# The last tile of a fused recurrence and MLP: order of the closing matmuls, layout of token halves and split of the last stores

**Profile.** How to read it: one execution, slowest core, us unless ns; L and a number is a source line. 1 busy time by engine, 2 the same in 40 slices (tenths; PEclk the granted TensorE clock), 3 DMA queues, 4 the chain that set the end, 5 groups by cost and what they waited for, 6 DMA issues and landing times.

```text
span 1011.6 us, 12907 instructions
## 1 busy us (share of the span) xinstructions
PE 995.0 (98%) x4372; PEld 818.8 (81%) x4372; DVE 806.3 (80%) x1149; ACT 730.1 (72%) x1230; POOL 221.3 (22%) x154
## 2 busy tenths in 40 slices
PE   7999999999999999999999999999999999999997
PEld 6877888788788888878878878887887887888886
DVE  6897898888788788788778878878878877887765
ACT  5767777777777777777777777777777777777665
POOL 2488033104013111211300301311121040131000
PEclk9999999999999999999999999999999999999999
DMA  7202011102101010110110210011011021000001
GB/s 244 79 23 79 22 34 51 60 1 63 42 22 37 27 63 22 42 63 15 49 50 13 63 42 21 23 41 63 21 42 63 2 62 42 1 1 34 9 1 42
DMA packets 13522, 42.38 MB, mean 42 GB/s; under 512 B 1424, under 2 KB 2192, under 8 KB 13456
## 3 DMA queue, kind: packets, MB, share of 16 engines
q1 hardware_dynamic: 13456, 41.56, 12.2%
HBM read 29.10 MB, written 12.45 MB: 41 GB/s over the span
## 4 chain that ended last, share of the span: by engine, by line
PE 87%; DVE 4%; issue 3%; ACT 3%; POOL 1%; DMA 0%; SPq 0%; ACTq 0%; DVEq 0%; POOLq 0%
PE y_ps L947 15%; PE y_ps L948 14%; PE y_ps L949 14%; PE x_ps L929 8%; PE x_ps L930 7%; PE x_ps L931 7%; PE v_ps L931 4%; PE v_ps L930 4%; PE v_ps L929 4%; PE z_ps L929 2%; PE z_ps L930 2%; PE z_ps L931 2%; PE y_ps L911 1%; PE y_ps L913 1%; PE y_ps L912 1%
## 5 line engine op out<-in xcount | busy, mean ns | idle before, releaser
L732 DVE TENSOR_TENSOR g_lo<-g,g_hi 128x512 fp32r<-128x512 f32 (+1 forms) x352 | 271.1, 770 | 42.1 <-ACT g_hi L508 41.3
L947 PE MATMUL y_ps<-g_hi,w_out_hi 128*128 128x512 f32 (+1 forms) x704 | 275.6, 392 | 1.7 <-DVE g_lo L732 1.6
L948 PE MATMUL y_ps<-g_lo,w_out_hi 128*128 128x512 f32 (+1 forms) x704 | 273.5, 388 | 0.0
L949 PE MATMUL y_ps<-g_hi,w_out_lo 128*128 128x512 f32 (+1 forms) x704 | 273.5, 388 | 0.0
L508 ACT CAST g_hi<-g 128x512 fp32r<-128x512 f32 (+1 forms) x352 | 209.1, 620 | 14.4 <-DVE g L727 13.7
L947 PEld LDWEIGHTS y_ps<-g_hi,w_out_hi 128*128 128x128 f32 x704 | 132.1, 188 | 35.3 <-ACT y_sb L518 6.9
L949 PEld LDWEIGHTS y_ps<-g_hi,w_out_lo 128*128 128x128 f32 x704 | 132.1, 188 | 27.0
L948 PEld LDWEIGHTS y_ps<-g_lo,w_out_hi 128*128 128x128 f32 x704 | 132.2, 188 | 26.0
L499 ACT ACTIVATE g<-v_ps,half 128x512 f32<-128x512 f32 (+1 forms) x88 | 60.5, 687 | 58.3 <-DVE v_ps L722 58.3
L499 ACT ACTIVATE g<-z_ps,half 128x512 f32<-128x512 f32 (+1 forms) x88 | 60.4, 687 | 57.5 <-DVE z_ps L710 56.3
L716 DVE TENSOR_TENSOR h_sb<-v_ps,h_sb 128x512 f32<-128x512 f32 (+1 forms) x88 | 60.5, 688 | 43.4 <-PE v_ps L931 43.2
(11 more groups left out here) (153 smaller groups left out, 1866.6 us busy)
## 6 DMA issues: line engine op xcount, KB each, us to landing
z_sb<-in_z SPq DMA_DIRECT2D x21, 512.0 KB, 3.6
x_sb<-in_x SPq DMA_DIRECT2D x21, 512.0 KB, 4.5
out_y<-y_sb SPq DMA_DIRECT2D x9, 1024.0 KB, 4.2
w_out_raw<-in_w_out SPq DMA_DIRECT2D x8, 256.0 KB, 7.4
w_in_raw<-in_w_in SPq DMA_DIRECT2D x6, 256.0 KB, 6.7
out_y<-y_sb SPq DMA_DIRECT2D x3, 512.0 KB, 2.6
z_sb<-in_z SPq DMA_DIRECT2D x2, 480.0 KB, 4.1
x_sb<-in_x SPq DMA_DIRECT2D x2, 480.0 KB, 4.1
```

What stands on the lines that cost most here:

```text
L732: nc.vector.tensor_tensor(g_lo[:, u, 0:n], g[:, u, 0:n], g_hi[:, u, 0:n].bitcast(F32), ALU.subtract).then_inc(g_lo_ready[u], 1)
L947: nc.tensor.matmul(out, w_out_hi[:, f, at], g_hi[:, u, 0:n], start=opens, stop=False)
L948: nc.tensor.matmul(out, w_out_hi[:, f, at], g_lo[:, u, 0:n], start=False, stop=False)
L949: return nc.tensor.matmul(out, w_out_lo[:, f, at], g_hi[:, u, 0:n], start=False, stop=closes)
```

**Old kernel.**

| what | value |
| --- | --- |
| median of 3 runs | 1014.78 us (1013.46 to 1014.96) |
| the profiled execution, its own time | 1013.79 us |
| its span in the profile | 1011.6 us |
| TensorE (PE) busy | 995.0 us, 98% |
| VectorE (DVE) busy | 806.3 us, 80% |
| ScalarE (ACT) busy | 730.1 us, 72% |
| granted TensorE clock | 0.998 |
| the last two stores, 512 KB each, rows of 4,096 bytes, issue to landing | 2.6 us median |
| the head's second store, 512 KB, rows of 2,048 bytes, issue to landing | 3.0 us |

**Computes.**

```python
sig = 1.0 / (1.0 + np.exp(-f_logit))
f = lower_bound + (1.0 - lower_bound) * sig
for t in range(S):
    h = f[:, t] * h + (1.0 - f[:, t]) * x[:, t]
    y[:, t] = h
h = y.reshape(B * S, D) @ w_in
g = h * np.clip(h + 3.0, 0.0, 6.0) / 6.0
out = g @ w_out
```

**Modification.** In the last tile the two halves of the tokens are contiguous (512 tokens each) and no longer interleaved in runs of 4. The last block's down matmuls go in the order C11, C22, C12, C21, each for both output halves `d`; before it was C11, C21 for each `d`, and then C22, C12 for each `d`. ACT alone copies all four banks, SECOND first. SyncE issues three stores (512 KB for the SECOND half, then 256 KB for each `d` of the FIRST half) where it issued two of 512 KB.

```diff
+        def run(t):
+            return RUN if t < TILES - 1 else half_span(t)
+
-        def runs(row, h, n):
-            return row[:, 0:2 * n].rearrange("p (r h e) -> p r h e", h=2, e=RUN)[:, :, h, :]
+        def runs(row, h, t):
+            return row[:, 0:2 * half_span(t)].rearrange("p (r h e) -> p r h e", h=2, e=run(t))[:, :, h, :]
-        def packed(row, n):
-            return row[:, 0:n].rearrange("p (r e) -> p r e", e=RUN)
+        def packed(row, t):
+            return row[:, 0:half_span(t)].rearrange("p (r e) -> p r e", e=run(t))
...
                 else:
-                    for d in range(K):
-                        sp.wait_ge(y_copied[FIRST], K * t + d + 1)
-                        sp.wait_ge(y_tail_copied[d], d + 1)
-                        sp.dma_start(tokens_of(y, t)[:, d], y_sb[:, d, 0:n]).then_inc(y_tail_stored, 16)
+                    sp.wait_ge(y_copied[SECOND], K * (t + 1))
+                    sp.dma_start(tokens_of(y, t)[:, :, n:2 * n], y_sb[:, :, n:2 * n]).then_inc(y_tail_stored, 16)
+                    sp.wait_ge(y_copied[FIRST], K * t + 1)
+                    sp.dma_start(tokens_of(y, t)[:, 0, 0:n], y_sb[:, 0, 0:n]).then_inc(y_tail_stored, 16)
+                    sp.wait_ge(y_copied[FIRST], K * (t + 1))
+                    sp.dma_start(tokens_of(y, t)[:, 1, 0:n], y_sb[:, 1, 0:n]).then_inc(y_tail_stored, 16)
...
-            for d in range(K):
-                act.wait_ge(down_done[C21], K * LAST + 1 + d)
-                act.wait_ge(y_stored, 16 * t)
-                nc.scalar.copy(runs(y_sb[:, d], FIRST, n), packed(y_ps[:, FIRST, d], n)).then_inc(y_copied[FIRST], 1)
-            act.wait_ge(y_tail_ready, 1)
-            nc.scalar.copy(runs(y_sb[:, 0], SECOND, n), packed(y_ps[:, SECOND, 0], n)).then_inc(y_tail_copied[0], 1)
-            act.wait_ge(y_tail_ready, 2)
-            nc.scalar.copy(runs(y_sb[:, 1], SECOND, n)[:, 0:n // (2 * RUN)],
-                           packed(y_ps[:, SECOND, 1], n)[:, 0:n // (2 * RUN)]).then_inc(y_tail_copied[1], 1)
+            for h, d in ((SECOND, 0), (SECOND, 1), (FIRST, 0), (FIRST, 1)):
+                copy_y(TILES - 1, h, d)
...
-            dve.wait_ge(y_tail_ready, 2)
-            dve.wait_ge(y_tail_copied[1], 1)
-            nc.vector.tensor_copy(runs(y_sb[:, 1], SECOND, n)[:, n // (2 * RUN):n // RUN],
-                                  packed(y_ps[:, SECOND, 1], n)[:, n // (2 * RUN):n // RUN]
-                                  ).then_inc(y_tail_copied[1], 1)
...
-            for d in range(K):
-                down(LAST, C11, d)
-                down(LAST, C21, d).then_inc(down_done[C21], 1)
-            for d in range(K):
-                down(LAST, C22, d)
-                down(LAST, C12, d).then_inc(y_tail_ready, 1)
+            for u in (C11, C22, C12, C21):
+                for d in range(K):
+                    down(LAST, u, d).then_inc(down_done[u], 1)
```

More of the change, by code:

```diff
@@ L155, in build @@
         y_copied = [sem(f"y_copied{h}") for h in range(2)]
-        y_tail_ready = sem("y_tail_ready")
-        y_tail_copied = [sem(f"y_tail_copied{d}") for d in range(K)]
         y_stored = sem("y_stored")
@@ L191, in head_bank, with state_half, source_of @@
             return (x_ps[:, 0, 0:n], x_ps[:, 1, 0:n], z_ps[:, 0:n], v_ps[:, 0:n])[s]
-        def runs(row, h, n):
-            return row[:, 0:2 * n].rearrange("p (r h e) -> p r h e", h=2, e=RUN)[:, :, h, :]
-        def packed(row, n):
-            return row[:, 0:n].rearrange("p (r e) -> p r e", e=RUN)
-        def state_half(k, h, n):
-            return runs(x_sb[:, k], h, n)
-        def source_of(o, n):
+        def run(t):
[4 more added lines that the diff above has]
+            return row[:, 0:half_span(t)].rearrange("p (r e) -> p r e", e=run(t))
+        def state_half(k, h, t):
+            return runs(x_sb[:, k], h, t)
+        def source_of(o, t):
             if o == A11_B11:
-                return state_half(0, FIRST, n)
+                return state_half(0, FIRST, t)
             if o == A12_B21:
-                return state_half(1, FIRST, n)
+                return state_half(1, FIRST, t)
             if o == S4_B22:
-                return state_half(1, SECOND, n)
-            return packed({S1_T1: t_a, S2_T2: t_b, S3_T3: t_c, A22_T4: t_a}[o], n)
+                return state_half(1, SECOND, t)
+            return packed({S1_T1: t_a, S2_T2: t_b, S3_T3: t_c, A22_T4: t_a}[o], t)
         def pair(j):
@@ L288, in _ @@
                     load_next(t + 2)
-                n = 2 * half_span(t)
+                n = half_span(t)
                 if t < TILES - 1:
@@ L292, in _ @@
                     sp.wait_ge(y_copied[SECOND], K * (t + 1))
-                    sp.dma_start(tokens_of(y, t), y_sb[:, :, 0:n]).then_inc(y_stored, 16)
+                    sp.dma_start(tokens_of(y, t), y_sb[:, :, 0:2 * n]).then_inc(y_stored, 16)
                 else:
-                    for d in range(K):
-                        sp.wait_ge(y_copied[FIRST], K * t + d + 1)
-                        sp.wait_ge(y_tail_copied[d], d + 1)
-                        sp.dma_start(tokens_of(y, t)[:, d], y_sb[:, d, 0:n]).then_inc(y_tail_stored, 16)
+                    sp.wait_ge(y_copied[SECOND], K * (t + 1))
[4 more added lines that the diff above has]
+                    sp.dma_start(tokens_of(y, t)[:, 1, 0:n], y_sb[:, 1, 0:n]).then_inc(y_tail_stored, 16)
             sp.wait_ge(y_stored, 16 * (TILES - 1))
-            sp.wait_ge(y_tail_stored, 16 * K)
+            sp.wait_ge(y_tail_stored, 16 * 3)
         @block.gpsimd
@@ L355, in rest_of_op @@
                 pool.wait_ge(op_hi_ready[o], t + 1)
-                nc.gpsimd.tensor_tensor(packed(operand_lo(t, o), n), source_of(o, n),
-                                        packed(operand_hi(t, o), n).bitcast(F32),
+                nc.gpsimd.tensor_tensor(packed(operand_lo(t, o), t), source_of(o, t),
+                                        packed(operand_hi(t, o), t).bitcast(F32),
                                         ALU.subtract).then_inc(op_ready[o], 1)
@@ L364, in make_t1 @@
                     pool.wait_ge(op_ready[A22_T4], t)
-                nc.gpsimd.tensor_tensor(packed(t_a, n), state_half(0, SECOND, n), state_half(0, FIRST, n),
+                nc.gpsimd.tensor_tensor(packed(t_a, t), state_half(0, SECOND, t), state_half(0, FIRST, t),
                                         ALU.subtract).then_inc(t1_ready, 1)
@@ L373, in make_t2 @@
                     pool.wait_ge(op_ready[S2_T2], t)
-                nc.gpsimd.tensor_tensor(packed(t_b, n), state_half(1, SECOND, n), packed(t_a, n),
+                nc.gpsimd.tensor_tensor(packed(t_b, t), state_half(1, SECOND, t), packed(t_a, t),
                                         ALU.subtract).then_inc(t2_ready, 1)
@@ L380, in make_t3 @@
                     pool.wait_ge(op_ready[S3_T3], t)
-                nc.gpsimd.tensor_tensor(packed(t_c, n), state_half(1, SECOND, n), state_half(0, SECOND, n),
+                nc.gpsimd.tensor_tensor(packed(t_c, t), state_half(1, SECOND, t), state_half(0, SECOND, t),
                                         ALU.subtract).then_inc(t3_ready, 1)
@@ L387, in make_t4 @@
                 pool.wait_ge(op_ready[S1_T1], t + 1)
-                nc.gpsimd.tensor_tensor(packed(t_a, n), state_half(1, FIRST, n), packed(t_b, n),
+                nc.gpsimd.tensor_tensor(packed(t_a, t), state_half(1, FIRST, t), packed(t_b, t),
                                         ALU.subtract).then_inc(t4_ready, 1)
@@ L467, in round_op @@
                     act.wait_ge(t4_ready, t + 1)
-                nc.scalar.copy(packed(operand_hi(t, o), n), source_of(o, n)).then_inc(op_hi_ready[o], 1)
+                nc.scalar.copy(packed(operand_hi(t, o), t), source_of(o, t)).then_inc(op_hi_ready[o], 1)
             def make_gate(t, k):
@@ L517, in copy_y @@
                     act.wait_ge(y_stored, 16 * t)
-                nc.scalar.copy(runs(y_sb[:, d], h, n), packed(y_ps[:, h, d], n)).then_inc(y_copied[h], 1)
+                nc.scalar.copy(runs(y_sb[:, d], h, t), packed(y_ps[:, h, d], t)).then_inc(y_copied[h], 1)
             def head_sig(i):
@@ L667, in _ @@
             round_g(LAST, C21, half_span(TILES - 1))
-            t, n = TILES - 1, half_span(TILES - 1)
-            for d in range(K):
-                act.wait_ge(down_done[C21], K * LAST + 1 + d)
-                act.wait_ge(y_stored, 16 * t)
-                nc.scalar.copy(runs(y_sb[:, d], FIRST, n), packed(y_ps[:, FIRST, d], n)).then_inc(y_copied[FIRST], 1)
-            act.wait_ge(y_tail_ready, 1)
-            nc.scalar.copy(runs(y_sb[:, 0], SECOND, n), packed(y_ps[:, SECOND, 0], n)).then_inc(y_tail_copied[0], 1)
-            act.wait_ge(y_tail_ready, 2)
-            nc.scalar.copy(runs(y_sb[:, 1], SECOND, n)[:, 0:n // (2 * RUN)],
-                           packed(y_ps[:, SECOND, 1], n)[:, 0:n // (2 * RUN)]).then_inc(y_tail_copied[1], 1)
+            for h, d in ((SECOND, 0), (SECOND, 1), (FIRST, 0), (FIRST, 1)):
```

(7 more changed lines are left out.)

**After the run.** New time over old: 0.997, so close to no change.

The changed kernel takes 1011.36 us (median of 8 runs, 1011.14 to 1011.75), the kernel before in the same session 1014.61 us (8 runs, 1013.46 to 1015.37). The ratio is 0.997, with a 95% interval of 0.9959 to 0.9981: faster by 0.3%, or 3.25 us between the medians, and the interval spans 1.9 to 4.2 us. In a second session the same pair stood at 1011.41 us (9 runs) and 1013.87 us (31 runs), a ratio of 0.9975 (0.9965 to 0.9985), or 2.46 us.

A forecast was written before the change was run, and what follows sets the result against it. TensorE was taken to bound the kernel near its end. Its last group would end 2.0 us earlier and the copies 2.2; with store queueing, 2.1 us (between 1.8 and 2.4) was taken off, giving 1012.7 us, range 1011.6 to 1013.9.

The forecast's parts named there:

- The main cause: Last block's down matmuls: TensorE idles 1.57 us for C21's low part; reordering removes this, ending the last group 2.0 us earlier.
- ACT's single copy: Last bank's copy after TensorE ends: one ACT copy of 0.59 us where two half copies and a handover took 0.89.
- The queue takes some back: Final stores: two of 256 KB queue behind the large one, so data ends 1.8 us earlier; 2.4 if the queue keeps up.
- Short rows drain at half the rate: Rival, final three stores: draining takes 5.2 us from 1006.1, giving 1015.5 us; slower by over 0.2% had chance 0.02.
- the level that the gain was subtracted from: Whole kernel's starting time: 1014.78 us, a median of three runs of the kernel before, from which 2.1 us was taken.
- The sum for the tail: From the last block's first C11 product to the end: 2.1 us less, taken between 1.8 and 2.4.

**Why the prediction was right about the mechanism and too slow in its number.**

The prediction gave 1012.7 us, 1011.6 to 1013.9; the measured median was 1011.36 us, just below that range.

**The main cause, right.** TensorE waited 1.57 us for the low part of C21, which VectorE makes last, while C22, whose inputs were ready, stood behind it in its program. With C21 moved to the end, the wait is gone, and with it the slow first matmul after the wait (0.51 us, its successor 0.34 us behind it where the others follow at 0.23). TensorE ended 1.92 us earlier, counted from the last block's first C11 product; 2.0 was forecast. With this order alone, and ACT copying all banks, the kernel took 1012.22 us against 1013.87: 1.65 us, the larger part of what the whole change gave in the same session (2.46 us).

**ACT's single copy, right.** The forecast was 0.59 us in place of 0.89 for the last bank. From the end of TensorE to the end of the last copy it was 0.61 us with ACT copying alone, in the old order and in the new, and 0.91 before.

**The queue takes some back, right.** The forecast was that the early copies would find the large store still ahead of them. Measured: the last data ended 1.9 us earlier (forecast 1.8 with the stores queued and 2.4 without; the 2.1 taken between the two had no row behind it), while the copies ended 2.2 us earlier. A store of 256 KB landed in 2.0 us where the queue was free, and in 2.9 to 3.0 us in the changed kernel. The layout, the three stores and ACT's copies without the new order gave 1.12 us (1012.75 us); with the new order and ACT's copies in place, the layout and the stores add only 0.35 us in the tail.

**Short rows drain at half the rate, the rival for a slower end, did not happen.** 1 MB in rows of 2,048 bytes flowed in 2.7 us, about 390 GB/s; with the new order and rows of 4,096 bytes the same 1 MB took 2.5 us, about 420 GB/s. The Trainium skill, "DMA: Bandwidth & Descriptors", section "Specifications", puts the shortest transfer at full rate at 512 bytes; the two sizes here lie above it, and neither trace shows a rate anywhere near half.

**The step that failed: the level that the gain was subtracted from.** The sum for the tail was 2.1 us, and the traces have 2.0. The prediction took it from 1014.78 us, a median of three runs that lay between 1013.46 and 1014.96, and so put everything ahead of the tail at the level of that median. The changed kernel was not found at that level: it came out 3.25 us below the kernel before in the first session (1011.36 against 1014.61) and 2.46 us below it in the second (1011.41 against 1013.87). From the 1013.87 us of 31 runs, the same sum gives 1011.8 us, inside the range and 0.4 us above the measured time; from the fastest of the three runs that the prediction had, 1013.46, it gives 1011.4. The range began at 1011.6, so it did not allow for a changed kernel whose start is as early as in that fastest run.

What moves the level is the start. The last block's first C11 product started between 999.41 and 1000.75 us in six traces, with the tail the same within 0.1 us for each kernel traced twice. The spread is there within the first 56 us: ACT's first gate operation on the first tile started between 54.66 and 56.09, and from there to the last block all six traces agree within 0.25 us. VectorE's first operation on the first load had waited 1.90 us for it in one trace and 2.71 us in another, of kernels with the same start. The fastest runs of the two kernels, where the start cost least, lie as far apart as the tails do: 1013.12 us before and 1011.05 after, 2.07 us.

**What stays open** is why the changed kernel's runs all lie near its fastest. Of 50 runs of the kernel before, 19 took over 1 us more than its fastest; of 17 runs of the changed kernel, none did; with the new order in the old layout it was 5 of 11, with the new layout in the old order 2 of 11. This is what makes the medians 3.25 and 2.46 us apart where the tails are 2.0. It may be chance of when the runs were taken, or something in the changed program that acts on the start, and no run here separates the two. The intervals of both sessions, 1.9 to 4.2 and 1.5 to 3.5 us, hold 2.0. What the traces do exclude is that the new layout saves time in the last tile ahead of the tail: from the tile's first gate operation to the last block's first C11 product it is 156.54 to 156.58 us in all six, with either layout.

**What to carry to other kernels.**

At the end of a kernel, where nothing is left to fill a wait, order the last products by when their inputs are finished, and put the one whose input comes last at the end; look for the last idle time in brackets on the bounding engine. Then split the stores so that the last is small, but count the queue: gains of the copies and of the stores do not add once the data flows without a pause. A change that two edits share counts once. And when the gain is of the size of the spread of the kernel before (here 2.1 us in 31 runs), forecast from that spread, its fastest runs included, and not from one median of three.

**What the runs showed of the hardware.**

The same program, unchanged, started its last block up to 0.35 us apart in two traces, and its time spread over 2.1 us in 31 runs. VectorE's first operation on the first load lay as far apart, at 5.58 us in one trace and 5.93 in the other. TensorE's granted clock in the first 20 us differs between executions too. These rows give, for a stretch, its length, TensorE's busy time and instructions, the granted clock, and the DMA share and rate; first the kernel before, then its second trace, then the kernel with the new order in the old layout:

```profile
9.00:12.00 3.00, 2.65 (x9) 0.73 1.03 361
12.00:14.00 2.00, 1.61 (x5) 0.55 1.04 395
14.00:20.00 6.00, 4.36 (x20) 1.00 1.01 390
```

```profile
9.00:12.00 3.00, 2.31 (x6) 0.50 1.04 384
12.00:14.00 2.00, 2.00 (x7) 0.50 1.06 410
14.00:20.00 6.00, 4.55 (x20) 0.88 0.95 366
```

```profile
9.00:12.00 3.00, 2.68 (x9) 0.81 1.03 372
14.00:20.00 6.00, 5.13 (x17) 0.69 0.96 370
```

The stretch at the lower level (0.5, 1.2 GHz) came after TensorE had waited, 2.0 us for its first operand in the first trace and 3.2 us in the second, and it lay over more of the first products in the second. In the third, VectorE's first operation was early (5.35 us) and yet ACT's first gate operation on the first tile was the latest of all six traces, at 56.09 against 55.13 us in the first trace, and the granted clock was 0.69 from 14 to 20 us where it had been 1.00. That the clock cost this time is likely and not shown, as no run here changed the clock alone. The Trainium skill, "TensorE: Matmul & The Clock Gate", section "Part 1: The HAM clock gate (the "warmup" mystery)", says that how many matmuls run at the lower clock at the start differs between runs of one kernel; the first two traces, of one kernel, agree.

The idle time of 1.57 us at the end did not bring the granted clock down: it stayed at 1.00 through the matmuls that followed. The first of them took 0.50 and 0.51 us against 0.39 or 0.40 for the others.

Data of the stores reached 492 GB/s in single slices of 0.125 us, and some 390 to 420 GB/s over whole stores: 1 MB in 2.7 us in rows of 2,048 bytes and in 2.5 us in rows of 4,096, from one core.
